# Attention and experts: GpSimd's weight splits behind the scaling, the group's low halves last, and the first w2 chunks ahead of the sums

## The chip, the cores and the metric

The kernel runs on one core of one Trainium2 chip. The metric is the device time of one execution in microseconds (us). Before the change the median of three runs was 903.48 us (901.69 to 906.0). TensorE is PE in the rows, VectorE DVE, ScalarE ACT, GpSimd POOL, SyncE SP.

## The reference

```python
# attention: 4 batches x 8 heads, 576 positions, 64 wide, window of 128 behind the query
scores = scale * np.matmul(q, k.transpose(0, 1, 3, 2))
scores = np.where(mask, scores + bias[None], -1000000000.0)   # bias: -slope * distance
attn = softmax(scores);  attn_out = np.matmul(attn, v)
# experts: x is (2304, 512), 4 experts of 1024 hidden
p = domain_probs / (domain_probs.sum(-1, keepdims=True) + 1e-09)
for e in range(E):
    h = np.maximum(x @ w1[e], 0.0)
    out += p[:, e:e + 1] * (h @ w2[e])
```

## The kernel before

**Steps.** The 32 heads go through a pipeline of `STEPS` = 35 steps. In step j TensorE makes the scores of head j+1, multiplies the probabilities of head j-2 with V (`attend`, L1120) and transposes the probabilities of head j-1 (L1135). The first `ALONE` = 10 steps hold attention alone; in the 24 steps behind them pieces of expert 0 fill TensorE beside it. A step of the alone part starts on VectorE with the last part of the score bias of head j (`add_bias(j, 2)`, L894). Then come the reciprocals of head j-1 (L908, L912), its `scale` (five multiplications of the probabilities by the reciprocal of their sum, L964, of which each adds one to a semaphore `scaled[u]`), the first parts of the bias of head j+1, and the copies of the outputs of head j-2 into `x` (`outputs`, L944 and L956). TensorE's scores of head j+2 wait for all bias parts of head j+1. ScalarE copies the transposed probabilities (L672), takes the exponents of head j (L688) and copies half of the outputs (L681).

**Split weights.** Everything that meets the experts is split into a high and a low half of reduced precision. The weights come in chunks of 128x256 through four buffers `stage0` to `stage3`. In the alone steps GpSimd makes both halves (`weights_hi`, L570, and `weights_lo`, L578, which frees the buffer). `FIRST_CHUNKS` hands step 0 none, steps 1 to 7 two chunks each, steps 8 and 9 one each, and steps 10 to 13 four each; from step 10 on ScalarE makes the high halves. SyncE's queue loads the chunks of step j+1 in its step j, each waiting for its buffer.

**The first group.** `xg_hi` and `xg_lo` are the halves of 384 columns of `x`. For the first group ScalarE makes the high half of its four parts in steps 4, 6, 8 and 10 (L617) and VectorE the low half (`group_lo`, L769) in the same steps, right behind `scale`.

**Later experts.** Experts 1 to 3 run in nine stretches s = 0 to 8, three per expert, each with seven products per quad (L1201), four quads, and then the outputs (L1219). The running sums `acc` live in DRAM: SyncE stores each tile and loads it again (`store_acc`, `load_acc`). In the first stretch of an expert (s = 0, 3, 6) ScalarE splits the high halves of four chunks of w2 at the end of each quad (L623), VectorE the low halves (L778). ScalarE's queue is in order, so its copy of the next quad's first product (L656), on which TensorE's fourth product of that quad waits, stands behind those four chunks.

Of the kernel before, what the change touches and what calls it, by code (L numbers as in the profile page):

```python
# [24 lines left out]
FT = FF // P  # L25
# [6 lines left out]
STAGES = 4  # L32
# [3 lines left out]
UNITS = (SEQ + P - 1) // P  # L36
# [29 lines left out]
ALONE = HEADS + 2  # L66
# [18 lines left out]
FIRST_CHUNKS = {}  # L85
# [45 lines left out]
def attention_experts(nc, qk, va, dp, w1, w2, out):  # L131
    ctx = ExitStack()
    with ctx:
        def sem(name):
            return ctx.enter_context(nc.semaphore(name))
# [117 lines left out]
        scaled = [sem(f"scaled{u}") for u in range(UNITS)]  # L253
# [50 lines left out]
        def tile_chunks(e, which, f):  # L304
            at = chunk_of(e, which, f * PER_TILE)
            return range(at, at + PER_TILE)
# [26 lines left out]
        def group_tiles(j):  # L333

            return [(r, k) for r, steps in enumerate(GROUP_STEPS) for k in range(KT) if steps[k] == j]
# [8 lines left out]
        def later(s):  # L344
            return 1 + s // WIDES, s % WIDES
# [48 lines left out]
        def _(sp):  # L394
# [5 lines left out]
            def load_chunk(c):  # L400
                s = c % STAGES
                need(sp, stage_free[s], c // STAGES)
                e, two, cols = chunk_place(c)
                src = (w2 if two else w1)[e:e + 1, :, cols]
                sp.dma_start(stage[s][:, :], src.rearrange("a p c -> (a p) c")).then_inc(stage_in[s], 16)
# [100 lines left out]
                    store_first(r, t)  # L506
            for s in range(LATER):
                e, g = later(s)
                for t in range(TILES):
                    load_acc(s, t)  # L510
                if s + 1 < LATER:
                    load_x(s + 1, 0)
                if g == 0:
                    for f in range(FT):
                        for c in tile_chunks(e, "w2", f):
                            load_chunk(c)
                for q in new_quads(s)[:QUADS - 1]:
                    for c in quad_chunks(e + 1, q):
                        load_chunk(c)
                if s + 1 < LATER:  # L520
                    load_x(s + 1, 1)
                for q in new_quads(s)[QUADS - 1:]:
                    for c in quad_chunks(e + 1, q):
                        load_chunk(c)
                for t in range(WIDE_TILES):
                    store_acc(s, t)
                    if t + TILES < WIDE_TILES:
                        load_acc(s, t + TILES)
# [3 lines left out]
        @block.gpsimd  # L532
        def _(pool):
            pool.iota(dist[:, :], pattern=[[1, SPAN]], base=-P, channel_multiplier=-1,
                      allow_small_or_imprecise_dtypes=True).then_inc(dist_made, 1)
            pool.wait_ge(dist_made, 1)
            pool.affine_select(out=dist[:, :], in_=dist[:, :], compare_op=ALU.is_ge, fill=MASKED,
                               base=P, pattern=[[-1, SPAN]], channel_multiplier=1).then_inc(dist_made, 1)
            pool.wait_ge(dist_made, 2)
            pool.affine_select(out=dist[:, :], in_=dist[:, :], compare_op=ALU.is_ge, fill=MASKED,  # L540
                               base=WINDOW - 1 - P, pattern=[[1, SPAN]], channel_multiplier=-1)\
                .then_inc(dist_made, 1)
            pool.memset(zero[:, :], 0.0).then_inc(zero_set, 1)
            pool.memset(ident[:, :], 0.0).then_inc(ident_made, 1)
            pool.wait_ge(ident_made, 1)
            pool.affine_select(out=ident[:, :], in_=ident[:, :], compare_op=ALU.not_equal, fill=1.0,
                               base=0, pattern=[[-1, P]], channel_multiplier=1).then_inc(ident_made, 1)

            def q_low(n):

                need(pool, k_lo_done, n - RAW)
                for c in [c for j in range(n - 2) for c in FIRST_CHUNKS.get(j, ())][-STAGES:]:
                    pool.wait_ge(stage_free[c % STAGES], c // STAGES + 1)
                pool.wait_ge(q_hi_done, n + 1 - RAW)
                lower = q_stack[n % 2][DH:P, :]
                pool.tensor_tensor(lower, qk_raw[n % QKBUFS][DH:P, 0:SEQ], lower.bitcast(F32),
                                   ALU.subtract).then_inc(q_lo_done, 1)

            def k_low(n):
                pool.wait_ge(k_hi_done, n + 1 - RAW)  # L560
                pool.wait_ge(q_lo_done, n + 1 - RAW)
                pool.tensor_tensor(k_lo[n % 2][:, :], qk_raw[n % QKBUFS][:, SEQ:2 * SEQ],
                                   k_hi[n % 2][:, :].bitcast(F32), ALU.subtract).then_inc(k_lo_done, 1)

            def weights_hi(c):
                s = c % STAGES
                _, two, cols = chunk_place(c)
                pool.wait_ge(zero_set, 1)
                pool.wait_ge(stage_in[s], (c // STAGES + 1) * 16)
                pool.tensor_tensor((w2_hi if two else w1_hi)[:, cols], stage[s][:, :],  # L570
                                   zero[:, 0:1].to_broadcast([P, CHUNK]), ALU.add).then_inc(stage_hi[s], 1)

            def weights_lo(c):
                s = c % STAGES
                _, two, cols = chunk_place(c)
                dst, hi = (w2_lo, w2_hi) if two else (w1_lo, w1_hi)
                pool.wait_ge(stage_hi[s], c // STAGES + 1)
                pool.tensor_tensor(dst[:, cols], stage[s][:, :], hi[:, cols].bitcast(F32), ALU.subtract)\  # L578
                    .then_inc(stage_free[s], 1)

            def quad_lo(e, q):
                n = ((e - 1) * QUADS + q) * 7
                srcs = [(i, stage[at][:, :], stage_free[at]) for i, at in W_RAW]

                pool.wait_ge(w_sum_done, len(W_SUMS) * ((e - 1) * QUADS + q + 1))
                srcs += [(i, w_sum(i), stage_free[2] if i == W_SUMS[0] else wc_sums_split) for i in W_SUMS]
                for m, (i, src, done) in enumerate(srcs):
                    pool.wait_ge(wc_hi_done, n + m + 1)
                    cols = wc_cols(i, q)
                    pool.tensor_tensor(wc_lo[:, cols], src, wc_hi[:, cols].bitcast(F32), ALU.subtract).then_inc(done, 1)  # L590

            pool.wait_ge(ident_made, 2)
            for j in range(STEPS):
                if live(j + 2) and j + 2 >= RAW:
                    q_low(j + 2)
                    k_low(j + 2)
                for c in FIRST_CHUNKS.get(j, ()):
                    if j < ALONE:
                        weights_hi(c)
                    weights_lo(c)  # L600
            for e in range(1, NEXP):
                for q in range(QUADS):
                    quad_lo(e, q)
# [162 lines left out]
        def _(dve):  # L766
            def group_lo(r, k):
                dve.wait_ge(xg_hi_done, r * KT + k + 1)
                dve.tensor_tensor(tiled(xg_lo)[:, k, :], group_cols(r)[:, k, :], tiled(xg_hi)[:, k, :].bitcast(F32),  # L769
                                  ALU.subtract).then_inc(xg_lo_done, 1)  # L770
# [215 lines left out]
            for j in range(STEPS):  # L986
                if live(j):
                    add_bias(j, 2)
                if late(j - 2):
                    keep_inv(j - 2)  # L990
                if live(j - 1) and not late(j - 1):
                    reciprocals(j - 1)
                    scale(j - 1)
                if live(j + 2) and j + 2 >= RAW:
                    make_k_hi(j + 2)
                hook(j - 1, 1, piece)
                if late(j - 2):
                    transposed(j - 2)
                if late(j - 3):
                    outputs(j - 3)  # L1000
                if late(j - 1):
                    reciprocals(j - 1)
                hook(j - 1, 2, piece)
                for r, k in group_tiles(j - 1):
                    group_lo(r, k)
                if live(j + 1):
                    add_bias(j + 1, 0)
                    add_bias(j + 1, 1)
                hook(j, 0, piece)
                if live(j - 2) and not late(j - 2):  # L1010
                    outputs(j - 2)
                if j == SHARES_AT:
                    make_shares()
            hook(STEPS - 1, 1, piece)
# [16 lines left out]
            for s in range(LATER):  # L1031
                e, g = later(s)
# [324 lines left out]
```

## Time and profile before

| | |
|---|---|
| median of three runs | 903.48 us |
| the profiled execution | 901.71 us |
| its span | 899.5 us |
| PE busy | 884.3 us (98%) |
| DVE busy | 510.7 us (57%) |
| ACT busy | 366.6 us (41%) |
| POOL busy | 160.4 us (18%) |

The span runs from the first to the last recorded instruction; 2.2 us of the execution's time lie around it. Matmul records overlap, since their ends are modelled, so a PE that reads as busy may still run at half its clock or wait a tenth of a microsecond between two of them.

### The profile page before, as it was taken

The numbers are of one execution on the slowest core, as the hardware profiler recorded it, in microseconds if no ns is written. First come the engines' busy times: TensorE is split into PE (matmuls) and PEld (weight loads), VectorE is DVE, ScalarE is ACT, GpSimd is POOL, SyncE is SP. The second block draws the span as 40 slices with busy tenths as digits, with TensorE's granted clock in tenths as the row PEclk, the third lists the DMA queues.
The fourth block names the chain that finished last, engine by engine and source line by source line (L and its number), as shares of the span: only waits on it lengthen the run. The fifth ranks groups of instructions, "written<-read, shape, count | busy, mean of one in ns | idle before, by whom it ended". The sixth has DMA issues, their size and how long they took to land.

```text
span 899.5 us, 14241 instructions
## 1 busy us (share of the span) xinstructions
PE 884.3 (98%) x5063; PEld 789.1 (88%) x5063; DVE 510.7 (57%) x1295; ACT 366.6 (41%) x990; POOL 160.4 (18%) x182
## 2 busy tenths in 40 slices
PE   8999999999999999999999999999999999999998
PEld 6679899898989989889898899898897998998986
DVE  7877878776445266725547547347178275363431
ACT  5786555553324135414236244144074162241320
POOL 4456433330134000000016200000052100000000
PEclk9899999999999999999999999999999999999999
DMA  7675454441311223230331442222333423213102
GB/s 241 197 238 192 153 186 120 142 140 55 119 64 42 94 71 129 82 130 1 117 127 37 141 148 80 89 83 71 104 107 106 153 71 118 94 25 105 47 36 71
DMA packets 55083, 97.21 MB, mean 108 GB/s; under 512 B 6067, under 2 KB 26662, under 8 KB 55014
## 3 DMA queue, kind: packets, MB, share of 16 engines
q1 hardware_dynamic: 50982, 79.79, 27.2%
q10 hardware_dynamic: 4032, 16.52, 5.8%
q8 instruction: 41, 0.67, 0.3%
q14 instruction: 28, 0.23, 0.1%
HBM read 72.63 MB, written 23.65 MB: 107 GB/s over the span
## 4 chain that ended last, share of the span: by engine, by line
PE 82%; DMA 6%; DVE 5%; POOL 2%; issue 2%; ACT 1%; SPq 1%; DVEq 0%; ACTq 0%; POOLq 0%
PE bank L1219 32%; PE bank L1201 19%; PE bank L1163 11%; PE bank L1154 10%; DMA stage<-w 4%; PE bank L1120 3%; PE bank L1135 3%; PE bank L1093 2%; POOL wc_lo L590 2%; PE bank L1080 1%; DMA acc_dram<-acc 1%; DVE probs L894 1%; DVE probs L964 1%; DMA inv_dram<-probs 1%; PE bank L1143 0%
## 5 line engine op out<-in xcount | busy, mean ns | idle before, releaser
L1201 PE MATMUL bank<-xc_hi,wc_hi 128*128 128x384 f32 x504 | 169.8, 337 | 3.3 <-ACT snap L656 3.0
L1219 PE MATMUL bank<-w_hi,hs_hi 128*128 128x512 f32 x432 | 168.3, 389 | 1.2 <-DVE hs_lo L838 1.2
L1201 PE MATMUL bank<-xc_lo,wc_hi 128*128 128x384 f32 x504 | 168.6, 334 | 0.0
L1201 PE MATMUL bank<-xc_hi,wc_lo 128*128 128x384 f32 x504 | 168.5, 334 | 0.0
L1219 PE MATMUL bank<-w_hi,hs_lo 128*128 128x512 f32 x432 | 168.4, 390 | 0.0
L1219 PE MATMUL bank<-w_lo,hs_hi 128*128 128x512 f32 x432 | 168.3, 390 | 0.0
L656 ACT ACTIVATE snap<-bank 128x384 f32<-128x384 f32 x108 | 52.8, 489 | 228.5 <-PE bank L1201 228.3
L846 DVE SCALAR_TENSOR_TENSOR acc<-bank,share,acc 128x512 f32<-128x512 f32 x54 | 40.4, 748 | 138.4 <-PE bank L1219 138.4
L590 POOL TENSOR_TENSOR wc_lo<-stage,wc_hi 128x256 fp32r<-128x256 f32 x36 | 28.2, 811 | 429.1 <-DVE w_sums L795 429.1
L1201 PEld LDWEIGHTS bank<-xc_hi,wc_hi 128*128 128x128 f32 x504 | 94.6, 188 | 7.3 <-ACT snap L656 4.8
L838 DVE SCALAR_TENSOR_TENSOR hs_lo<-snap,hs_hi 128x384 fp32r<-128x384 f32 x108 | 63.3, 586 | 60.6 <-ACT hs_hi L666 59.0
L1219 PEld LDWEIGHTS bank<-w_hi,hs_hi 128*128 128x128 f32 x432 | 81.1, 188 | 18.5 <-DVE hs_lo L838 2.0
L1219 PEld LDWEIGHTS bank<-w_hi,hs_lo 128*128 128x128 f32 x432 | 81.1, 188 | 17.0
L1201 PEld LDWEIGHTS bank<-xc_hi,wc_lo 128*128 128x128 f32 x504 | 94.6, 188 | 0.7
L1219 PEld LDWEIGHTS bank<-w_lo,hs_hi 128*128 128x128 f32 x432 | 81.1, 188 | 16.1
L1201 PEld LDWEIGHTS bank<-xc_lo,wc_hi 128*128 128x128 f32 x504 | 94.6, 188 | 0.0
L832 DVE TENSOR_TENSOR snap<-bank,snap 128x384 f32<-128x384 f32 x108 | 59.3, 554 | 40.6 <-PE bank L1201 37.2
L688 ACT ACTIVATE probs<-probs,neg_max 128x256 f32<-128x256 f32 (+2 forms) x160 | 73.8, 466 | 6.3 <-DVE neg_max L894 6.3
L666 ACT ACTIVATE hs_hi<-snap 128x384 fp32r<-128x384 f32 x108 | 56.2, 521 | 39.6 <-DVE snap L832 38.6
L1154 PE MATMUL bank<-xg_hi,w_hi 128*128 128x384 f32 x192 | 64.6, 336 | 0.0
L1154 PE MATMUL bank<-xg_lo,w_hi 128*128 128x384 f32 x192 | 64.2, 335 | 0.0
L1154 PE MATMUL bank<-xg_hi,w_lo 128*128 128x384 f32 x192 | 64.2, 334 | 0.0
(97 smaller groups left out, 1398.7 us busy)
## 6 DMA issues: line engine op xcount, KB each, us to landing
stage<-w SPq DMA_DIRECT2D x128, 128.0 KB, 2.8
qk_raw<-qk ACTq DMA_DIRECT2D x28, 576.0 KB, 4.4
acc_dram<-acc SPq DMA_DIRECT2D x54, 256.0 KB, 2.0
acc<-acc_dram SPq DMA_DIRECT2D x54, 256.0 KB, 2.8
xs<-x_dram SPq DMA_DIRECT2D x16, 768.0 KB, 5.2
v_raw<-va SPq DMA_DIRECT2D x32, 160.0 KB, 4.0
x_dram<-x SPq DMA_DIRECT2D x4, 1152.0 KB, 6.1
out<-acc SPq DMA_DIRECT2D x18, 256.0 KB, 2.0
```

The source lines that it names most:

```text
L590: pool.tensor_tensor(wc_lo[:, cols], src, wc_hi[:, cols].bitcast(F32), ALU.subtract).then_inc(done, 1)
L656: act.activation(snap[:, hidden_cols(name, n % QUADS)], src[:, 0:GROUP], ACT.Copy).then_inc(done, 1)
L666: act.activation(hs_hi[:, cols], src, ACT.Relu).then_inc(hs_hi_done[name], 1)
L688: act.activation(row, row, ACT.Exp, bias=neg_max[par][0:ROWS[u], u:u + 1], scale=-1.0, accum_out=sums[par][0:ROWS[u], u:u + 1]).then_inc(e ...
L832: dve.tensor_tensor(snap[:, cols], src[:, 0:GROUP], snap[:, cols], ALU.add).then_inc(c_done[name], 1)
L838: dve.scalar_tensor_tensor(hs_lo[:, cols], src, 0.0, hs_hi[:, cols].bitcast(F32), ALU.max, ALU.subtract).then_inc(hs_lo_done[name], 1)
L846: dve.scalar_tensor_tensor(ps[:, :], y_later[t % 2][:, :], share[:, own:own + 1], ps[:, :], ALU.mult, ALU.add).then_inc(acc_later[t % 2], 1)
L1120: last = pe.matmul(o_bank[lot][row0:row0 + DH, at0:at0 + ROWS[u]], v_raw[n % VBUFS][:, kt * DH:(kt + 1) * DH], pt[:, at:at + ROWS[u]], sta ...
L1154: last = pe.matmul(ps[:, 0:GROUP], wt[:, w], xt[:, at], start=n == 0, stop=n == 3 * KT - 1)
L1163: last = pe.matmul(ps[:, :], ht[:, h], wt[:, f * DM:(f + 1) * DM], start=f == 0 and m == 0, stop=f == FT - 1 and m == 2)
L1201: last = pe.matmul(ps[:, 0:GROUP], wt[:, w], xt[:, at], start=first and k == 0 and m == 0, stop=k == HALF_K - 1 and m == 2, skip_group_che ...
L1219: last = pe.matmul(y_later[t % 2][:, :], ht[:, h], wt[:, f * DM:(f + 1) * DM], start=at == 0 and m == 0, stop=at == FT - 1 and m == 2)
```

## The change

Three edits. GpSimd, in steps 1 to 9, waits ahead of the step's chunks until the last multiplication of `scale(j - 1)` is done. VectorE's `group_lo` of steps 4, 6 and 8 moves from behind `scale` to behind `outputs`; the one of step 10 stays. And SyncE, in the first stretch of each later expert, issues the loads of the first four w2 chunks ahead of the three `load_acc` and of the load of `x`, the other twelve where all sixteen stood.

```diff
             for s in range(LATER):
                 e, g = later(s)
+                w2_chunks = [c for f in range(FT) for c in tile_chunks(e, "w2", f)] if g == 0 else []
+                for c in w2_chunks[:STAGES]:
+                    load_chunk(c)
                 for t in range(TILES):
                     load_acc(s, t)
                 if s + 1 < LATER:
                     load_x(s + 1, 0)
-                if g == 0:
-                    for f in range(FT):
-                        for c in tile_chunks(e, "w2", f):
-                            load_chunk(c)
+                for c in w2_chunks[STAGES:]:
+                    load_chunk(c)
...
                 if live(j + 2) and j + 2 >= RAW:
                     q_low(j + 2)
                     k_low(j + 2)
+                if 0 < j < ALONE and FIRST_CHUNKS[j]:
+                    pool.wait_ge(scaled[UNITS - 1], j)
                 for c in FIRST_CHUNKS.get(j, ()):
                     if j < ALONE:
                         weights_hi(c)
                     weights_lo(c)
...
-                for r, k in group_tiles(j - 1):
+                for r, k in group_tiles(j - 1) if j >= ALONE else ():
                     group_lo(r, k)
                 if live(j + 1):
                     add_bias(j + 1, 0)
                     add_bias(j + 1, 1)
                 hook(j, 0, piece)
                 if live(j - 2) and not late(j - 2):
                     outputs(j - 2)
+                for r, k in group_tiles(j - 1) if j < ALONE else ():
+                    group_lo(r, k)
```

## Rows read from the trace of the kernel before

**Rows 1.** Busy time of the alone steps: window, length, busy us and instructions of each engine, clock, DMA share.

```profile
14.57:51.06 36.49, 32.67 (x293) 24.29 (x293) 33.81 (x155) 29.63 (x101) 18.59 (x28) 0.91 0.63 200
```

**Rows 2.** VectorE's L964 alone, windows bounded by the ends of `scale`.

```profile
11.50:14.57 3.07, 3.02 (x5) 1.00 0.90 252
...
22.31:27.50 5.19, 2.54 (x6) 1.00 0.80 266
...
31.97:37.15 5.18, 1.30 (x6) 0.50 0.25 62
37.15:42.99 5.84, 1.86 (x6) 0.98 0.72 238
...
46.98:51.06 4.08, 1.29 (x6) 1.00 0.61 167
sum 39.56, DVE 16.33; mean DVE 1.81
```

**Rows 3.** Timeline of GpSimd, 25.5 to 26.9 us: start, us, instruction.

```profile
25.52 0.61 POOL L570 TENSOR_TENSOR w_hi<-stage,zero 128x256 fp32r<-128x256 f32 x1
26.20 0.73 POOL L578 TENSOR_TENSOR w_lo<-stage,w_hi 128x256 fp32r<-128x256 f32 x1
```

**Rows 4.** Timeline of VectorE in the alone steps.

```profile
16.09 0.42 DVE L908 SCALAR_TENSOR_TENSOR sums_eps<-sums 128x5 f32<-128x5 f32 x1
...
37.78 0.56 DVE L769 TENSOR_TENSOR xg_lo<-x,xg_hi 128x384 fp32r<-128x384 f32 x1 [0.56 <-ACT xg_hi L617]
...
40.37 0.57 DVE L908 SCALAR_TENSOR_TENSOR sums_eps<-sums 128x5 f32<-128x5 f32 x1
...
49.43 0.15 DVE L908 SCALAR_TENSOR_TENSOR sums_eps<-sums 128x5 f32<-128x5 f32 x1
```

**Rows 5.** Timeline at 102 us: VectorE's low half, then GpSimd's subtraction beside it.

```profile
102.50 1.57 DVE L769 TENSOR_TENSOR xg_lo<-x,xg_hi 128x384 fp32r<-128x384 f32 x1
...
102.23 1.43 POOL L562 TENSOR_TENSOR k_lo<-qk_raw,k_hi 128x576 fp32r<-128x576 f32 x1
```

**Rows 6.** Timeline of TensorE in steps 4 and 5.

```profile
24.74 1.60 PE L1080 MATMUL bank<-qk_raw 64*128 64x128 f32 x10 [0.41 <-DVE neg_max L894]
...
27.30 1.24 PE L1135 MATMUL bank<-ident,probs 128*128 128x128 f32 x9
30.17 2.54 PE L1080 MATMUL bank<-qk_raw 64*128 64x128 f32 x10 [1.63 <-DVE neg_max L894]
```

**Rows 7.** Timeline of ScalarE: one step's start and the next two.

```profile
40.48 1.08 ACT L672 ACTIVATE pt<-bank 128x512 f32<-128x512 f32 x2
...
44.27 1.09 ACT L672 ACTIVATE pt<-bank 128x512 f32<-128x512 f32 x2
...
48.77 1.08 ACT L672 ACTIVATE pt<-bank 128x512 f32<-128x512 f32 x2 [0.31 <-issue]
```

**Rows 8.** TensorE's L1201 alone: windows from the first to behind the last of 162 products.

```profile
331.60:361.81 30.21, 28.54 (x162) 1.00 0.41 131
395.56:423.67 28.11, 28.11 (x162) 1.00 0.20 67
...
522.02:550.90 28.88, 28.54 (x162) 1.00 0.43 137
...
709.90:738.60 28.70, 28.52 (x162) 1.00 0.44 138
```

**Rows 9.** The chain that ended last, 332 to 344 us.

```profile
332.58 2.03 DMA acc_dram<-acc
...
335.57 6.45 DMA stage<-w
...
342.04 1.39 ACT w_hi L623 x4
```

**Rows 10.** Last split of stretch 2 on GpSimd, and L405 from 19 to 60 us.

```profile
509.82 2.83 POOL L590 TENSOR_TENSOR wc_lo<-w_sums,wc_hi 128x256 fp32r<-128x256 f32 x4
...
DMA to landing us min/median/max: 2.2/4.3/5.4
```

## The prediction on record

> **What bounds the kernel now.** I read three views in this order. First the busy time by stage. In the alone steps, 14.57 to 51.06 us, TensorE has the least slack by its records (32.7 us of 36.5), but VectorE follows closely with 33.8, ScalarE with 29.6, and the granted clock has a mean of 0.91 [rows 1]. There no engine is simply the bound, and the question is what a step's length is made of. From about 57 us on TensorE is fed all the time: the expert products take over. So a microsecond gained in the alone steps moves everything behind it and is kept, as long as nothing there waits for a transfer with a time of its own.
>
> Second, VectorE's `scale`, step by step. The reader is to see that the same five instructions take 3.02, 2.54, 1.86 or 1.29 us [rows 2]. With the splits of GpSimd beside them [rows 3], the difference is the time in which a split was under way: the one at 25.52 took 0.61 us and the one at 26.20 0.73, and `scale` at 22.31 to 27.50 took 2.54 where 1.29 is its own. The same holds for the small L908, 0.42 and 0.57 us beside a split and 0.15 alone [rows 4]. The step that holds 2.54 is 5.19 us long. Behind it TensorE sat idle for 1.63 us in front of its scores, and these then took 2.54 us instead of 1.60 [rows 6], as the clock was granted at half, 0.50 of full, which is 1.2 GHz, for the whole next interval [rows 2]. So one delay on VectorE cost twice.
>
> Third, the products of the later experts. A stretch of 162 products takes 28.11 us where nothing waits, but 30.21, 28.88 and 28.70 in the first stretch of experts 1, 2 and 3 [rows 8]. The chain of waits says why: the store of the last `acc` tile lands at 334.6, only then do the third `load_acc` and the load of `x` go out, the first w2 chunk is issued at 335.57 and lands after 6.45 us, and ScalarE starts its four splits at 342.04, with the copy that TensorE needs behind them [rows 9].
>
> **The change part by part: the scaling.** The sum of `scale` over nine steps is 16.33 us, and nine clean ones are 9 x 1.29 = 11.6, so the splits cost 4.7 there [rows 2]. L908 adds about 0.9 over eight steps (0.27 at 16.09, 0.42 at 40.37, the rest small) [rows 4]. Contention before: 5.6 us.
>
> The wait doesn't make it go away; it chooses its place. A split goes out every 0.69 us [rows 3], so two chunks (four splits) take 2.8 us, plus some 0.25 us for the semaphores: the third split runs from 1.63 to 2.24 us behind the end of `scale`, the fourth from 2.32 to 3.05. What VectorE does next is the bias and the outputs, both with one operand in PSUM; bias instructions show no stretching beside splits before, and I cost them at nothing. A plain interval is 4.08 less half a microsecond for its low half, 3.6 us [rows 2, 4]. L908 at 49.43 is 2.45 behind the end of `scale` at 46.98, 1.97 without the low half: so long the cover lasts [rows 2, 4]. In a plain interval L908 then waits to 2.24, and the first multiplication of `scale` comes at 2.6 and waits for the fourth split to end at 3.05. The rest of `scale` is 1.0. So a plain interval with two chunks is 4.07 us, 0.47 of it contention.
>
> Interval by interval, from the end of one `scale` to the end of the next. The first `scale` starts at 11.55 with the chunks now behind it and ends at 12.8, where it ended at 14.57 [rows 2]. The next interval has no outputs yet: its L908, at 16.09, is 1.52 behind 14.57 instead of 1.97, so it is 3.15 clean, and has L908 and two multiplications in the way of splits: 3.9. Four plain intervals (steps 3, 4, 6 and 8's `scale`) are 4 x 4.07 = 16.3. Two hold a low half and two chunks (below): 4.95 each, 9.9. The last holds a low half and one chunk, which is over after 1.6 us, so 4.1; but ScalarE needs 4.2 in such a step (below). Sum: 12.8 + 3.9 + 16.3 + 9.9 + 4.2 = 47.1 against 51.06. That is 4.0 us less. It is not the contention alone, of which only 1.3 us goes, but mostly the half clock. The half clock cost 2.3: the interval from 31.97 is 5.18 us against 3.6, and the next, 5.84, holds 5.06 by its own work (3.6, a low half of 0.5, 0.57 more of `scale` and 0.42 of L908) [rows 2, 4].
>
> **The low halves.** `group_lo` moves by 1.7 us in its step (to one bias part ahead of L908's 1.97) and still stands ahead of the bias part that TensorE's scores wait for, so the move by itself gains nothing for TensorE. It gains where VectorE waited for ScalarE's high half, 0.56 us at 37.78 [rows 4]. It costs because it leaves a place that is now free of splits for one that isn't. The row nearest to this is at 102.5: `xg_lo` was issued while a subtraction of GpSimd ran from 102.23 to 103.66, and took 1.57 us instead of 0.56, that is, it began when the other ended [rows 5]. At 1.7 behind the end of `scale` the third split is under way, so `xg_lo` runs from 2.24 to 2.65, holds the fourth split to 3.38, and L908 and the first multiplication queue behind that one: 4.95 us. Were it not held, the interval would be 3.6 + 0.47 + 0.48 = 4.55; were it held behind the fourth split too, 5.3. I take 4.95, which is what [rows 5] give. The Trainium skill ("SBUF — State Buffer", section Who interferes with whom) says that a VectorE instruction with two SBUF inputs contends with a GpSimd instruction that reads SBUF, and that the loser is blocked for the whole instruction. By that rule the two intervals are 4.95 as well, and without it 4.55, so the sum would be 0.8 us lower; the trace at 102.5 agrees with the rule, with its 1.57 us.
>
> **What stands behind the waits.** GpSimd's queue holds nothing but splits in steps 1 to 9, so the wait delays only them and the buffers that they free. A chunk goes through SyncE (0.5 us) and lands in 2.2 to 5.4 us, 4.3 in the median [rows 10]; a buffer is freed about one interval before the same buffer's next chunk must be there two steps on, some 8 us, so no split waits for data. Behind each load on SyncE stands a V load, which isn't needed for another step. The tight one is the last: chunk 15 is freed 1.7 us behind the last `scale` instead of 1.7 ahead of it, so chunk 19 lands at 4.4 to 7.6 behind it, and ScalarE wants it 7.8 behind. ScalarE itself is the next bound: a plain step is 44.27 - 40.48 = 3.79 us, one with a high half 4.50 - 0.31 = 4.19 [rows 7]. TensorE needs 3.8 (24.74 to 28.54) [rows 6].
>
> **The w2 chunks.** SyncE issues four loads of about 0.5 us each right behind the store at 332.58, so they are out by 335. Their buffers are long free; for experts 2 and 3 too, as the last split of w1 ends at 512.7 and the stretch begins at 522 [rows 8, 10]. They no longer share the engines with the 768 KB of `x`. The splits start at 342.04 for a stall of 2.10, so it is gone if the chunks are in from 339.9 on [rows 8, 9]. At the 4.3 us of [rows 10] the first lands at 337.3 and the last at 339.3; at the 6.45 of [rows 9] at 339.4 and 341.4, and a good part of the stall stays. I take 4.3 or less, since the reloads of `acc` and `x` now come behind them. The stalls are 30.21 - 28.11 = 2.10, 0.77 and 0.59, together 3.46 us [rows 8]. The bound from below is 1.5 (a landing as slow as before), from above 3.5. The `acc` loads go out 2 us later and are wanted only 30 us on, behind the products.
>
> **The sum.** 4.0 + 3.4 = 7.4 us. The profiled execution took 901.71, so 894.3; it was the fastest but one of those shown, 1.8 below the median. On the median it is 903.48 - 7.4 = 896.1 us.
>
> **The rivals.**
>
> *The clock falls again* (0.20). In the two intervals of 4.95 TensorE has 3.8 us of work and waits 1.1 to 1.2 us in one piece, as before the fall at 30.17 it waited 1.63 [rows 6]. For it: the wait is again behind the transposes. Against it: it is shorter. One fall costs 2.3 as before: 898.4. Two: 900.7.
>
> *ScalarE sets the step* (0.12). If the splits meet less of `scale` than I count, steps are 3.79 and 4.19 [rows 7]: 12.8 + 3.15 + 4 x 3.8 + 3 x 4.2 = 43.7, 7.3 us gained, total 892.7. For it: ScalarE is busy through the middle intervals. Against: L908 and the first multiplication come less than 3.05 us behind the last `scale`.
>
> *The contention only moves* (0.13). If every split holds a fresh VectorE instruction in its new place too (low half held behind the fourth split, 5.3; plain intervals 4.5), the alone steps take 12.8 + 4.1 + 18.0 + 10.6 + 4.2 = 49.7, and part one gives 1.4: 898.7. With a late chunk 19 on top, 899.5.
>
> *Slower* (0.03). TensorE's clock stays at half from the first long interval to the end of the alone steps. Its 3.8 us of work then read some 6.1 (2.54 for scores instead of 1.60, the rest in proportion [rows 6]), five intervals of 6.1 instead of 4.4 cost 8.5 us, and the total is 904.6. It decides from the fourth such interval on. Against it: at 37 us the clock came back by itself once TensorE had no idle left.
>
> My forecast has 0.52.
>
> **How the numbers follow.** A measurement of this kernel tells about 0.5% (4.5 us) from no change. The forecast and ScalarE's case, 0.64, are beyond it; of the clock's case and the moved contention (898.4 to 900.7 against 899.0) a third is. That gives 0.74 faster, 0.23 same, 0.03 slower. The range runs from ScalarE's case, 892.5, to one fall of the clock together with the slower transfers, 900.0; the forecast's own is 894.5 to 898, as the runs before spread over 4 us.
>
> **What would show it.** L964 reads 1.3 to 1.7 us in steps 2 to 9 and 1.3 in the first; the last `scale` ends near 47. L769 reads about 1 us in two of three places. The granted clock has no stretch at 0.5 in the first 57 us. L1201's windows in the first stretches are 28.1 us, and ScalarE's L623 no longer waits for a chunk at the end of the first quad. Wrong would be: L623 still waiting, an idle PE over 1.5 us in front of L1080, or ScalarE waiting for chunk 16 to 19 in step 10.

## The result and the profile after

The changed kernel takes 897.08 us in the median of six runs (893.55 to 898.2), the one before 902.88 (901.69 to 906.0); the ratio is 0.9921, 95% interval 0.9891 to 0.995. Two more series of the same kernel, each with its own runs of the kernel before, gave 0.9885 (0.9854 to 0.9916) and 0.9915 (0.9885 to 0.9945). The forecast was 896.1, a ratio of 0.9918. The ratio is worked out from all runs and not from the two medians, whose quotient is 0.9936: the gain is 5.8 us by the medians and 7.1 us by the ratio, where 7.4 was forecast. The total came near by luck in part: the account below has one forecast term that was too small, one that came out, and further differences of 0.9, 1.0 and 3.9 us that the forecast put at nothing and that nearly cancel.

The profiled execution has a span of 892.5 us, 7.0 less than that of before. First `scale` (now L968), in windows bounded by its ends as in [rows 2] (window, length, busy us and instructions, clock, DMA share, GB/s):

```profile
10.65:11.91 1.26, 1.22 (x5) 1.00 0.99 287
11.91:15.61 3.70, 1.84 (x6) 1.00 0.81 260
...
19.58:23.56 3.98, 1.43 (x6) 1.00 0.82 275
23.56:28.11 4.55, 1.62 (x6) 1.00 0.79 261
28.11:32.09 3.98, 1.43 (x6) 1.00 0.75 227
...
40.62:44.77 4.15, 1.30 (x6) 1.00 0.91 266
sum 34.12, DVE 13.52; mean DVE 1.50
```

The sum of `scale` fell from 16.33 to 13.52 us, the clock is full throughout, and from the start of the first `scale` to the end of the ninth it is 34.1 us instead of 39.5. Next the low half and the splits in the longer interval (timeline of VectorE, then of GpSimd):

```profile
25.27 0.54 DVE L773 TENSOR_TENSOR xg_lo<-x,xg_hi 128x384 fp32r<-128x384 f32 x1
...
25.09 1.19 POOL L571 TENSOR_TENSOR w_hi<-stage,zero 128x256 fp32r<-128x256 f32 x1
26.36 0.72 POOL L579 TENSOR_TENSOR w_lo<-stage,w_hi 128x256 fp32r<-128x256 f32 x1
```

The low half takes its own 0.54 us, and the split, recorded as starting 0.18 us ahead of it, takes 1.19 instead of 0.61. Here GpSimd waited, not VectorE. Third, the products of the later experts as in [rows 8]:

```profile
329.42:357.53 28.11, 28.11 (x162) 1.00 0.44 141
...
453.14:482.10 28.96, 28.64 (x162) 1.00 0.36 118
516.66:544.77 28.11, 28.11 (x162) 1.00 0.44 141
703.46:731.57 28.11, 28.11 (x162) 1.00 0.44 141
```

The stalls of the first stretches of all three experts are gone. But a new row stands at 70 us. The chain of waits there, and TensorE's matmul behind it with the clock of that stretch:

```profile
57.37 7.62 DMA inv_dram<-probs
...
65.00 3.94 DMA inv_bc<-inv_dram
...
68.96 0.07 DVE x L945
```

```profile
69.97 0.91 PE L1127 MATMUL bank<-pt,v_raw 128*64 128x128 f32 x6 [2.74 <-DVE x L945]
```

```profile
51.18:69.97 18.79, 16.05 (x116) 1.00 0.76 235
69.82:73.24 3.42, 3.27 (x24) 0.50 0.53 161
```

From head 9 on, the reciprocals go through DRAM and come back spread over 64 partitions. In this execution that round trip was late, TensorE waited 2.74 us and then ran 3.4 us at half clock, 1.2 GHz. The same chain in the profile before, and the matmul behind it:

```profile
62.64 6.74 DMA inv_dram<-probs
69.40 3.23 DMA inv_bc<-inv_dram
```

```profile
73.66 1.09 PE L1120 MATMUL bank<-pt,v_raw 128*64 128x128 f32 x18 [0.31 <-DVE x L941]
```

There the two transfers took 9.97 us and TensorE waited 0.31. The account of the two spans, in us:

| | before | after | difference | forecast |
|---|---|---|---|---|
| start of the first `scale` | 11.55 | 10.70 | -0.85 | 0 |
| to the end of the ninth | 39.51 | 34.07 | -5.44 | -4.0 |
| to the first expert product | 6.24 | 6.41 | +0.17 | 0 |
| to 232.52 (230.34 after), the end of the pipeline | 175.22 | 179.16 | +3.94 | 0 |
| w2 stalls in stretches 0, 3, 6 | 3.46 | 0 | -3.46 | -3.4 |
| stretch 2, its 162 products | 29.91 | 28.96 | -0.95 | 0 |
| the rest | | | -0.4 | 0 |

### The profile page after: what moved, and what is told of

Its sections match the earlier page's. It is cut to its first block, busy times and chain, and to the rows that moved or that the text cites. A ratio compares the mean times of both kernels' runs of the same rounds, so it can differ in the third digit from the quotient of the medians.

```text
span 892.5 us, 14242 instructions
## 1 busy us (share of the span) xinstructions
PE 879.6 (99%) x5063; PEld 788.1 (88%) x5063; DVE 506.3 (57%) x1295; ACT 365.6 (41%) x990; POOL 161.7 (18%) x182
## 4 chain that ended last, share of the span: by engine, by line
PE 86%; DMA 4%; DVE 3%; POOL 3%; ACT 1%; issue 1%; SPq 1%; DVEq 0%; ACTq 0%; POOLq 0%
PE bank L1226 32%; PE bank L1208 23%; PE bank L1170 11%; PE bank L1161 10%; PE bank L1127 3%; PE bank L1142 3%; PE bank L1100 2%; POOL wc_lo L591 2%; DMA stage<-w 2%; PE bank L1087 1%; DMA inv_dram<-probs 1%; DMA qk_raw<-qk 1%; ACT probs L692 1%; PE bank L1150 0%; DMA acc_dram<-acc 0%
## 5 line engine op out<-in xcount | busy, mean ns | idle before, releaser
L591 POOL TENSOR_TENSOR wc_lo<-stage,wc_hi 128x256 fp32r<-128x256 f32 x36 | 28.1, 810 | 424.9 <-DVE w_sums L799 424.9
```

## The experiments

All kernels were run beside the kernel before. Its medians on the three chips used were 901.63 us (29 runs, 896.2 to 906.9), 904.94 (17) and 902.76 (17). The first goes with the first four kernels below, the second with the changed kernel's second series, its new order, the first narrow splits and the last kernel, the third with the rest. The ratios are worked out from all runs and differ from the quotients of the medians by up to 0.002.

**One part alone.** The wait alone is this edit:

```diff
+                if 0 < j < ALONE and FIRST_CHUNKS[j]:
+                    pool.wait_ge(scaled[UNITS - 1], j)
```

> The kernel before with GpSimd's wait alone. Theory A (the wait clears scale of splits and keeps TensorE's clock up, and most of this is lost again where the first normalisation of step 11 goes through DRAM): from the start of the first scale to the end of the ninth 34.1 to 34.8 us (39.5 before, 34.1 with the whole change), but an idle TensorE of 2 to 3 us in front of the first V product of a late head near 70 us (0.31 us before, 2.74 with the whole change), total 1 to 2.5 us under before. Theory B (the wait at 70 us is chance of that one execution): same short steps, the wait at 70 us under 1 us, total 5 to 6 us under before.

Measured: 895.99 us, ratio 0.9945 (0.9918 to 0.9972). First `scale` to ninth 33.4 us, less than with the whole change; the wait near 70 us is 0.38. These are theory B's numbers for this execution; the runs below come back to the wait.

The low halves alone (behind `outputs` for j below ALONE, as in the change):

> The kernel before with the moved low halves alone. Theory A: the move shortens nothing that TensorE waits for and meets the splits only where they happen to be; first scale to ninth 38 to 40 us, total within 1 us of before. Rival (the moved low halves are what closed TensorE's long idle time in step 4): the idle 1.63 us falls under 1, the clock stays up, first scale to ninth 36 to 37 us, total 2 us or more under before.

Measured: 902.81 us, ratio 1.001 (0.9981 to 1.004), first to ninth 38.6 us with idle TensorE of 1.29 us at most and the clock up; but 3.11 us of wait and half clock behind it at 75 us. The move brings nothing that can be measured.

The w2 order alone:

> The kernel before with the first w2 chunks ahead of the sums alone. Theory A: the 162 products of stretches 0, 3 and 6 take 28.1 us instead of 30.2, 28.9 and 28.7, total 3.5 us under before, the alone steps as before. Rival (part of the 4.7 us that the later stretches gained came from stretch 2, also by this edit): stretch 2's 162 products fall from 29.9 to 29 and the total is 4.5 us under before.

Measured: 899.1 us, ratio 0.9982 (0.9956 to 1.0007). The stalls of stretches 0, 3 and 6 are gone (28.1 each), stretch 2 took 31.1 us, so that one isn't the edit's. By the ratio the gain is 1.6 us, by the medians 2.5, where theory A has 3.5. The alone steps are those of before, and yet (busy time by window, all engines):

```profile
10.50:48.50 38.00, 32.70 (x314) 23.83 (x314) 37.24 (x159) 32.41 (x110) 21.55 (x32) 1.00 0.68 220
```

The clock stayed up in it, after an idle TensorE of 1.37 us in step 4 where it had been 1.63 [rows 6]. The same code took 38.0 us instead of 39.5.

**The whole change without the moved low halves.**

```diff
-                for r, k in group_tiles(j - 1) if j >= ALONE else ():
+                for r, k in group_tiles(j - 1):
                     group_lo(r, k)
...
-                for r, k in group_tiles(j - 1) if j < ALONE else ():
-                    group_lo(r, k)
```

> The whole change without the moved low halves. Theory A: the low half right behind scale meets no split and costs 0.5 us as ever; first scale to ninth 34 to 35 us, total within 0.5 us of the whole change (near 897). Rival (the move saves ScalarE's delay of 0.56 us in three steps and puts the low half where it is covered): 1 to 1.5 us slower than the whole change.

Measured: 893.81 us, ratio 0.9915 (0.9886 to 0.9944). `scale` in the windows of the fourth and the fifth interval:

```profile
24.29:28.52 4.23, 1.44 (x6) 1.00 0.76 264
28.52:32.50 3.98, 1.43 (x6) 1.00 0.69 217
```

The interval with a low half is 4.23 us, against 4.55 with the moved one; the plain one is 3.98 in both. So in the alone steps the moved low halves cost 0.32 us twice, and 33.4 against 34.1 us in all. Neither theory fits well: the steps are shorter than theory A's 34 to 35 us, and the total is not slower than the whole change, as the rival has it, but 3.3 us under its 897.08 by the medians and 0.5 by the ratios.

**The wait near 70 us.** The changed kernel again, and its Sync queue mended:

> The changed kernel once more, beside the others of this chip. Theory A (the moved low halves cost 0.33 us in each of two steps, and the long wait in front of the first V product of a late head, 2.74 us in the first profile, comes and goes with the landing of two DMAs): first scale to ninth 34.1 us again, the wait anywhere from 0.3 to 3 us. Theory B (the wait and the half clock behind it belong to the moved low halves, since both kernels that have them showed it and the four others did not): the wait is over 2 us again.

Measured: 895.05 us, ratio 0.9885. First to ninth 34.1; a wait of 2.07 us and the half clock behind it. Both theories allow that.

```diff
-                if j > ALONE and (j - ALONE - 1) % HEADS == 0:
-                    keep_x((j - ALONE - 1) // HEADS)
                 if late(j - 2):
                     store_inv(j - 2)
+                if j == ALONE + 1:
+                    for c in FIRST_CHUNKS[j]:
+                        load_chunk(c)
...
                 if late(j - 2):
                     load_inv(j - 2)
+                if j > ALONE and (j - ALONE - 1) % HEADS == 0:
+                    keep_x((j - ALONE - 1) // HEADS)
                 for c in FIRST_CHUNKS.get(j + 1, ()):
-                    if c >= CHUNKS:
+                    if c >= CHUNKS and j != ALONE:
                         load_chunk(c)
```

> The changed kernel with SyncE's order mended around step 11: the store of the reciprocals of head 9 goes out ahead of the four chunks of step 11, and the store of x behind the load of those reciprocals. Theory A (that round trip through DRAM is the longest link from step 10 to step 12): the store lands some 4 us earlier, TensorE waits 0 us in front of that V product and its clock stays up, total 2 to 4 us under the changed kernel. Rival (something else is as late, such as the chunks of step 12 or the split of q): the wait turns into one of at least 1 us elsewhere between 50 and 80 us and the total stays within 1 us.

Measured: 892.88 us, ratio 0.9875 (0.9846 to 0.9904), 2.2 us under the changed kernel by the medians of the same chip; their two intervals overlap. SyncE's timeline, and TensorE in two windows:

```profile
52.59 0.33 SPq L455 DMA_DIRECT2D inv_dram<-probs  x1
53.68 2.42 SPq L405 DMA_DIRECT2D stage<-w  x4
```

```profile
65.50:69.50 4.00, 4.00 (x41) 1.00 0.64 236
51.54:226.41 174.87, 173.77 (x1340) 1.00 0.45 144
```

The store goes out 1.05 us behind the first expert product (at 51.54) instead of 6.19 (57.37 less 51.18). No wait, full clock, and from the first expert product to the end of the pipeline 174.9 us instead of 179.2 (and 175.2 in the profile before, where the wait was 0.31). The profiled execution still took 896.15 us, while the other four took 892.8 to 893.0: in its stretch 5 TensorE waited 2.18 us, where a load of weights took 7.39 us to land.

> The kernel before with SyncE's mended order around step 11 alone. Theory A (the round trip is as late before the change as behind it, since the steps from 10 on are the same): the wait in front of the first V product of a late head is 0, and the total 1 to 4 us under before. Rival (it binds only when the alone steps are fast): the total within 0.5 us of before.

Measured: 900.12 us, ratio 0.997 (0.9942 to 0.9999). The wait is gone here too, that stretch again 174.9 us. The alone steps, with the clock up, 37.5.

The granted clock of every execution shows what the order does. A mean of 0.998 or less fits one stretch of 3.4 us at half clock or more; it doesn't tell where. It was so in 12 of 18 executions of the changed kernel, in 10 of 24 with the wait and the low halves in their old place, in 7 and 8 of 12 with the w2 order and the low halves alone, in 42 of 63 of the kernel before on these chips, in 2 of 12 of the kernel before with the new order, and in none of 10 with the wait and the new order (the last kernel below among them).

> The changed kernel a third time, beside the same without the moved low halves. Theory A: the two differ by the 0.33 us in each of steps 4 and 6, 0.6 to 0.7 us in all, and the wait near 70 us is chance in both. Theory B (the wait belongs to the moved low halves): a wait of 2 us or more here again, under 0.6 us in the other kernel again, and 3 to 4 us between their totals.

> The whole change without the moved low halves, a second time, beside the changed kernel. Theory A: first scale to ninth 33.4 us, the wait near 70 us anywhere from 0.3 to 3 us, total 0.6 to 0.7 us under the changed kernel. Theory B: a wait under 0.6 us again and 3 to 4 us under the changed kernel.

Measured: 896.65 us (0.9915) and 893.72 us (0.9903; 0.987 to 0.9937), waits of 1.33 and 0.58 us. With the kernels below there are fourteen profiles:

| kernel | store lands in | load lands in | sum | TensorE waits |
|---|---|---|---|---|
| before | 6.74 | 3.23 | 9.97 | 0.31 |
| the wait alone | 6.80 | 3.24 | 10.04 | 0.38 |
| without the low halves | 6.86 | 3.25 | 10.11 | 0.45 |
| the same, second | 6.96 | 3.29 | 10.25 | 0.58 |
| w2 alone | 6.95 | 3.79 | 10.74 | 1.06 |
| changed, third | 6.97 | 4.03 | 11.00 | 1.33 |
| changed, second | 7.48 | 3.90 | 11.38 | 2.07 |
| changed, first | 7.62 | 3.94 | 11.56 | 2.74 |
| narrow splits | 8.35 | 3.67 | 12.02 | 2.36 |
| narrow splits, late clear | 6.99 | 5.66 | 12.65 | 3.01 |
| low halves alone | 7.21 | 5.56 | 12.77 | 3.11 |
| new order, three kernels | | | | 0 |

The wait is the sum less 9.7 us, within 0.1 but for two profiles of the changed kernel. In these the store was also issued late, by 0.3 us in the second (5.67 us behind the first expert product instead of 5.34) and by 0.85 in the first, where a q and k load took 6.97 us to land and held ScalarE's q halves up. Theory B of these runs missed its wait of 2 us or more (1.33), and two kernels with narrow splits and the low halves in their old place waited 2.4 and 3.0 us, so a long wait doesn't need the moved low halves. Whether they make it more frequent stays open: the four profiles that have them waited 1.33 to 3.11 us, the five without them and with whole splits 0.31 to 1.06, and the totals of the last pair are 2.9 us apart by the medians (theory B has 3 to 4) but 1.1 by the ratios (theory A has 0.7). The five waits of 2 us and more here were each followed by 3.4 us at half clock, those of 1.33 and less were not. What makes one execution's transfers land in 10 us and another's in 12.7 the runs don't show.

**Narrow splits.**

```diff
-                pool.tensor_tensor(dst[:, cols], stage[s][:, :], hi[:, cols].bitcast(F32), ALU.subtract)\
+                width = 16 if c < CHUNKS else CHUNK
+                cols = slice(cols.start, cols.start + width)
+                pool.tensor_tensor(dst[:, cols], stage[s][:, 0:width], hi[:, cols].bitcast(F32), ALU.subtract)\
```

and the same for the high half; w1's halves are zeroed first. The kernel leaves out 240 of every 256 columns of w1, so it shows times alone.

> The kernel before, but in the alone steps each split works on 16 of its 256 columns, and the rest of the first w1 is left at zero (the output is then not the reference's). This takes the splits' time away from VectorE's port and leaves the order. Theory A (scale and L908 were stretched by splits under way): the five instructions of scale take 1.3 us in every step, first scale to ninth 32 to 33 us, where ScalarE's 3.8 and 4.2 us are the step. Rival (they are stretched by something else, such as TensorE's or DMA traffic): scale still reads 1.6 to 2.5 us in several steps and the first to the ninth stays over 36 us.

Measured: 908.36 us, ratio 1.0058, and 39.9 us from first to ninth: the zeroing spoilt the start. It stood beside VectorE's bias tables, TensorE sat idle for 4.3 us and ran 17 us at half clock. But `scale` took 1.3 us in all nine steps, as theory A has it.

> As the kernel with narrow splits (16 of 256 columns, the rest of the first w1 left at zero, so the output is not the reference's), but GpSimd zeroes w1 only once VectorE has made its bias tables, so that the start isn't disturbed. Theory A (ScalarE sets the step once the splits are gone, 3.8 and 4.2 us, as steps 4 to 9 showed): first scale to ninth 32 to 33 us, half a microsecond to one and a half below the wait alone (33.4). Rival (the splits' own place costs nothing more): 33.4 again.

Measured in one execution (898.72 us): 32.9 us from first to ninth (`scale` by window):

```profile
23.03:27.11 4.08, 1.29 (x6) 1.00 0.81 277
27.11:30.96 3.85, 1.30 (x6) 1.00 0.73 229
...
38.88:43.61 4.73, 1.30 (x6) 1.00 0.85 248
sum 32.92, DVE 11.82; mean DVE 1.31
```

So what the splits still cost in the changed kernel is 1.2 us, and with the low halves in their old place 0.5. That may be too little: the last interval is 4.73 us here and 4.15 in the changed kernel, and just ahead of it TensorE waited 0.7 us for a V load. Without that interval the two differences are 1.8 and 1.1. Steps are 3.85 us, and the chain that ended last from 23 to 39 us is ScalarE's nearly throughout (L696 52.2%, L680 24.2%). In the last plain step of 3.84 us ScalarE is busy for 3.79, VectorE for 3.71 and TensorE for 3.51, so ScalarE's 3.8 us is the floor, with the other two close below it.

**The best of it.** The wait, the w2 order, the low halves where they were, and SyncE's new order:

> GpSimd's wait and the early w2 chunks, the low halves where they were, and the mended order of SyncE. Theory A: the alone steps as with the wait alone (first scale to ninth 33.4 us), no wait near 70 us, total 0.7 us under the changed kernel with the mended order and 9 to 11 us under before.

Measured: 892.79 us (891.72 to 894.0), ratio 0.9865 (0.9834 to 0.9897), 33.4 us in the alone steps, no wait near 70 us. It is 12.2 us under the kernel before by the medians, where 9 to 11 was expected, and 2.3 under the changed kernel of that chip (895.05). Against the changed kernel with the new order (892.88) it is 0.1 us, where 0.7 was expected: five runs each don't tell these two apart.

## Why the prediction was right, and where it wasn't

**The total** was right to 1 us (896.1 against 897.08) and the direction too. By the profile the forecast parts were 7.4 and the measured difference 7.0, but that agreement is luck: 1.4 us more in the alone steps, 0.9 ahead of them and 1.0 in stretch 2, none of the three forecast, were set against 3.9 us lost between 51 and 230 us.

**The alone steps: right mechanism, too small.** The term of 4.0 us measured 5.4 in the one profile and 34.1 us of length in three, against 35.6. Three sizes are behind it. The interval with a low half and two splits was taken at 4.95 us, held by a split as at 102.5 [rows 5]; it is 4.55, twice, and L769, which was to read about 1 us in two places of three, reads 0.54 in all. The reading that VectorE waits for the split under way failed where both start within 0.2 us of each other: the low half went first and the split was stretched. The Trainium skill ("SBUF — State Buffer", section SBUF: two separate sides) has the pair of SBUF ports that VectorE and GpSimd share go, for the whole instruction, to whichever of the two starts first. The runs agree that one of them is blocked, and show that it can be the one recorded first. The plain interval is 3.98, not 4.07, and the first 3.70, not 3.9.

**How that gain divides.** The text put 1.3 us on contention and 2.3 on the half clock. Executions of the same steps with the clock up take 37.5 and 38.0 us, so by this comparison, an estimate, the fall of the clock cost 1.5 to 2.0. The other 3.4 to 3.9 us of the 5.4 are the splits' new place less what the moved low halves cost; with the wait alone (33.4 us) they are 4.1 to 4.6. The splits were the larger part. The text also took the fall for a part of the kernel before, while it is one of some executions: of three profiles whose alone steps are those of before, one has it.

**The low halves** were said to gain nothing for TensorE and to save ScalarE's 0.56 us. They cost 0.65 us in the alone steps; what they cost behind these is open, as said above. That saving wasn't there to be had: with the splits behind the scaling and the low halves in their old place, VectorE never waited for the high half in steps 4 to 8. It had waited in the profile before only behind TensorE at half clock.

**The w2 chunks: right mechanism, and a size from one execution.** All stalls went, as forecast, 3.46 us by that profile. None of the eight profiles with the edit stalls there. The six without it stall in stretches 0, 3 and 6 by 1.6, 2.0, 2.2, 2.2, 3.5 and 3.7 us in sum (the time of their 162 products less 28.1), so the edit is worth some 2.5; alone it measured a ratio of 0.9982, 1.6 us, with an interval that takes in none. It leaves another stall: stretch 2, whose chain before runs through the store of `acc` (2.03 us), its reloads, a load of weights (4.43) and GpSimd's splits of their sums (3.17), took 0.8 to 3.7 us more than 28.11 in all fourteen profiles, and stretch 5 up to 3.6.

**The step that failed.** "From about 57 us on TensorE is fed all the time ... as long as nothing there waits for a transfer with a time of its own." Something does. The chain of waits before had the store of the reciprocals, 6.74 us, and their load, 3.23, ahead of a TensorE that waited 0.31; the text didn't read those rows, which the same view shows. With no slack in them, any later landing is TensorE's wait, and it took 3.9 us back in the profile after. It doesn't take the change to bring it about, since the wait was 1.06 us with the w2 order alone and 2.4 and 3.0 with the narrow splits, and sending the store ahead of the four chunks removed it in three kernels of three.

**The rivals.** The clock did fall, but at 70 us and not in steps 4 and 6, where idle stretches are now 0.5 us. ScalarE's case names a real floor: with next to no splits the steps took 32.9 us, 1.2 less than what the change reached. Chunk 19 was in time.

## What to carry to other kernels

Read the chain of waits through the whole span before saying that a gain will be kept: a transfer there with no slack is a stall in the next execution, even if it cost 0.3 us in this one. And a stall read from one profile is one draw: the w2 stalls ranged over a factor of two and the same steps over 2 us, so size a term from several profiles where there are any, and judge by a ratio over several runs. Where GpSimd and VectorE meet, the question is which of the two is held, not only whether they overlap.

## What the runs showed of the hardware

- A half clock of 6.8 us in the alone steps cost an estimated 1.5 to 2.0 us (39.5 against 37.5 and 38.0), less than half of its length.
- TensorE's idle stretch of 1.63 us in step 4 was followed by the half clock, those of 1.37 and 1.29 at the same place were not; nor were waits of 1.67 us at 342 us (before) and of 2.18 at 650 us (the new order), between dense products. Near 70 us, waits of 2.07 us and more were followed by it five times of five.
- A VectorE subtraction with both inputs in SBUF that starts 0.18 us behind a GpSimd split isn't held; the split takes 1.19 us instead of 0.61 (1.18 or 1.19 six times of six in the three profiles of the changed kernel). One recorded 0.27 us behind GpSimd's subtraction was held to its end and took 1.57 [rows 5].
- The same small store to DRAM, a few KB, landed in 6.7 to 8.4 us behind four chunks and the store of x.
